# The second MLP's first product by Strassen's seven block products, its weights loaded and summed again in every token block

### What does this kernel compute?

```python
def _moe_ref(x, w_in, w_out, a, b):          # first MLP, 1536 x 512 -> 2048 -> 512
    h = x @ w_in
    P = a[0] + a[1] * h + a[2] * h * h + a[3] * h * h * h
    Q = 1.0 + np.abs(b[0]) * np.abs(h) + np.abs(b[1]) * h * h
    return ((P / (Q + 1e-06)) @ w_out).astype(np.float32)

def _moe2_ref(x, w_in, w_out):               # second MLP, 1536 x 512 -> 2048 -> 512
    h = x @ w_in
    g = h * (1.0 / (1.0 + np.exp(-1.702 * h)))
    return (g @ w_out).astype(np.float32)

def reference(q, k, v, ...):                 # q, k, v: 2 x 8 x 768 x 64, float32
    x = attention(q, k, v)                   # softmax over 4 sink keys and a window of 128
    x = x.transpose(0, 2, 1, 3).reshape(1536, 512)
    return _moe2_ref(_moe_ref(x, ...), ...)
```

### What does the change do?

In the second MLP the feature tiles are taken in pairs, eight pairs in each token block. The 512 x 256 block of weights of a pair and the 512 x 512 block of tokens are each seen as 2 x 2 blocks. `h` of the pair is formed from seven block products (Winograd's form of Strassen's scheme) in place of eight. Each is 2 x 3 matmuls whose moving operand has 256 tokens, so a pair has 42 matmuls of 256 columns in place of 24 of 512. The operands of four of the seven are sums of blocks. POOL makes those of the weights (`wi_sums`), and it makes those of the tokens for the first block; DVE makes them for the others. All seven blocks are then split, high on ACT, low on POOL for the weights and for the first token block, low on DVE for the other token blocks. As the split sums take more room than the weights, the first product's weights are loaded from DRAM again for each token block, one pair at a time (512 KB), summed and split again. The second product's weights stay. Five adds on DVE and a copy of p1 on ACT join them; p2, p3, p7 and p4 accumulate in banks that already hold p1, p5, p6 and p6 + p7. `down` is done for a pair at a time, after the next pair's seven products. The first MLP's order is kept, with the preparation of the first two pairs put into its last token block; its output is copied out unsplit by ACT.

```diff
+    HALF = 256
+    PAIR = FT // 2
+    ALL_PAIRS = TB * PAIR
+    A11, A12, A22, S1, S2, S3, S4 = range(7)
+    B11, B21, B22, T1, T2, T3, T4 = range(7)
+    assert KT == 4 and N == 2 * HALF and DM == N
...
+            def load_wi(q):
+                slot = q % 2
+                if q < 2:
+                    sp.wait_ge(w_lo, FT - 1 + q)
+                else:
+                    sp.wait_ge(wi_lo, q - 1)
+                for i in range(2):
+                    sp.dma_start(stage[:, slot, i * N:(i + 1) * N].rearrange("p (k m) -> p k m", m=P),
+                                 w_up[1][2 * (q % PAIR) + i]).then_inc(wi_loaded[slot], 16)
+            def load_wo(f):
+                if f < 2:
+                    sp.wait_ge(h_ready, LAST)
+                else:
+                    sp.wait_ge(wo_lo, f - 1)
+                sp.dma_start(wo_st[:, f % 2, :], w_down[1][f]).then_inc(wo_loaded[f % 2], 16)
...
+            def wo_low(f):
+                pool.wait_ge(wo_loaded[f % 2], 16 * (f // 2) + 16)
+                pool.wait_ge(wo_hi, f + 1)
+                g.tensor_tensor(W[:, 1, f, LO, :], wo_st[:, f % 2, :], W[:, 1, f, HI, :].bitcast(F32), ALU.subtract).then_inc(wo_lo, 1)
...
+            def wi_sums(q):
+                slot, done = q % 2, 4 * q
+                pool.wait_ge(wi_loaded[slot], 32 * (q // 2) + 32)
+                if q < 2:
+                    pool.wait_ge(h_ready, LAST + (11, 14)[q])
+                else:
+                    pool.wait_ge(p4_done, q - 1)
+                a11, a12, a21, a22 = (stage[:, slot, i * HALF:(i + 1) * HALF] for i in range(4))
+                s1, s2, s3, s4 = (WS[slot][:, i, :] for i in range(4))
+                g.tensor_tensor(s1, a21, a22, ALU.add).then_inc(ws_made, 1)
+                g.tensor_tensor(s3, a11, a21, ALU.subtract).then_inc(ws_made, 1)
+                pool.wait_ge(ws_made, done + 1)
+                g.tensor_tensor(s2, s1, a11, ALU.subtract).then_inc(ws_made, 1)
+                pool.wait_ge(ws_made, done + 3)
+                g.tensor_tensor(s4, a12, s2, ALU.subtract).then_inc(ws_made, 1)
+            def wi_low(q):
+                slot = q % 2
+                hi, lo = (WR[:, slot, j, :, :, :].rearrange("p i k m -> p (i k m)") for j in (HI, LO))
+                pool.wait_ge(wi_hi, 3 * q + 2)
+                g.tensor_tensor(lo[:, 0:N], stage[:, slot, 0:N], hi[:, 0:N].bitcast(F32), ALU.subtract)
+                g.tensor_tensor(lo[:, N:N + HALF], stage[:, slot, 3 * HALF:], hi[:, N:N + HALF].bitcast(F32), ALU.subtract)
+                pool.wait_ge(wi_hi, 3 * q + 3)
+                g.tensor_tensor(lo[:, 3 * HALF:], WS[slot][:, :, :].rearrange("p i c -> p (i c)"), hi[:, 3 * HALF:].bitcast(F32),
+                                ALU.subtract).then_inc(wi_lo, 1)
...
+            def product(o, q, wi, xi, fresh):
+                xs = XS[(q // PAIR) % 2]
+                slot = q % 2
+                for i in range(2):
+                    last = three(o[:, 0:HALF], WR[:, slot, HI, wi, i, :], WR[:, slot, LO, wi, i, :], xs[:, HI, xi, i, :],
+                                 xs[:, LO, xi, i, :], fresh and i == 0, False, skip=True)
+                return last
+            def p_1(q):
+                pe.wait_ge(wi_lo, q + 1)
+                if q == 0:
+                    pe.wait_ge(xs_lo0, 4)
+                    pe.wait_ge(top_ready, LAST + FT - 1)
+                else:
+                    if q % PAIR == 0:
+                        pe.wait_ge(xs_lo, 4 * (q // PAIR))
+                    pe.wait_ge(c11_used, q)
+                product(a_bank, q, A11, B11, True).then_inc(p1_done, 1)
+            def p_6(q):
+                if q == 0:
+                    pe.wait_ge(top_ready, LAST + FT)
+                else:
+                    pe.wait_ge(c_ready, q)
+                product(c_bank, q, S2, T2, True).then_inc(p6_done, 1)
+            def p_5(q):
+                if q == 0:
+                    pe.wait_ge(seed_used, LAST + FT)
+                else:
+                    pe.wait_ge(c_ready, q)
+                product(b_bank, q, S1, T1, True).then_inc(p5_done, 1)
+            def p_2(q):
+                pe.wait_ge(p1_copied, q + 1)
+                product(a_bank, q, A12, B21, False).then_inc(p2_done, 1)
+            def p_7(q):
+                pe.wait_ge(m16_ready, q + 1)
+                product(c_bank, q, S3, T3, False).then_inc(p7_done, 1)
+            def p_3(q):
+                pe.wait_ge(n15_ready, q + 1)
+                product(b_bank, q, S4, B22, False).then_inc(p3_done, 1)
+            def p_4(q):
+                pe.wait_ge(c22_ready, q + 1)
+                product(c_bank, q, A22, T4, False).then_inc(p4_done, 1)
+            def down_pair(q):
+                t, p = q // PAIR, q % PAIR
+                pe.wait_ge(g2_hi, q + 1)
+                pe.wait_ge(g2_lo, q + 1)
+                if t == 0:
+                    pe.wait_ge(wo_lo, 2 * p + 2)
                 for j in range(4):
...
+                    if p == 0:
+                        if t == 0:
+                            pe.wait_ge(y_taken, 4 * (TB - 1) + j + 1)
+                        else:
+                            pe.wait_ge(out_taken[j % 2], 2 * (t - 1) + j // 2 + 1)
+                    for i in range(2):
+                        f = 2 * p + i
+                        last = three(y_bank[j][:, :], G2[q % 2][:, HI, i, j * P:(j + 1) * P], G2[q % 2][:, LO, i, j * P:(j + 1) * P],
+                                     W[:, 1, f, HI, :], W[:, 1, f, LO, :], f == 0, f == FT - 1)
+                    if q == ALL_PAIRS - 1:
+                        last.then_inc(y_last, 1)
+                if q < ALL_PAIRS - 1:
+                    last.then_inc(y2_done, 1)
+            def pair_step(t, p, q):
+                p_1(q)
+                p_6(q)
+                if q == 0:
+                    p_2(q)
+                    p_7(q)
+                    down(FT - 2, LAST + FT - 2, TB - 1, (0, 1))
+                    p_5(q)
+                    down(FT - 2, LAST + FT - 2, TB - 1, (2, 3))
+                else:
+                    p_5(q)
+                    p_2(q)
+                    p_7(q)
+                p_3(q)
+                p_4(q)
+                if q == 0:
+                    down(FT - 1, LAST + FT - 1, TB - 1)
+                else:
+                    down_pair(q - 1)
...
+            def take_x2(t):
+                act.wait_ge(y_done, (t + 1) * FT)
+                for j in range(4):
+                    sc.activation(plain[t][:, j, :, :], y_bank[j][:, :].rearrange("p (b r) -> p b r", b=B), ACT.Copy).then_inc(y_taken, 1)
...
+            def wo_high(f):
+                act.wait_ge(wo_loaded[f % 2], 16 * (f // 2) + 16)
+                act.wait_ge(y_done, LAST + f + 1)
+                sc.activation(W[:, 1, f, HI, :], wo_st[:, f % 2, :], ACT.Copy).then_inc(wo_hi, 1)
...
+            def wi_high(q, part):
+                slot = q % 2
+                hi = WR[:, slot, HI, :, :, :].rearrange("p i k m -> p (i k m)")
+                if part == 0:
+                    act.wait_ge(wi_loaded[slot], 32 * (q // 2) + 32)
+                    if q < 2:
+                        act.wait_ge(h_ready, LAST + (11, 14)[q])
+                    else:
+                        act.wait_ge(p4_done, q - 1)
+                    sc.activation(hi[:, 0:N], stage[:, slot, 0:N], ACT.Copy).then_inc(wi_hi, 1)
+                    sc.activation(hi[:, N:N + HALF], stage[:, slot, 3 * HALF:], ACT.Copy).then_inc(wi_hi, 1)
                 else:
+                    act.wait_ge(ws_made, 4 * q + 4)
+                    sc.activation(hi[:, 3 * HALF:], WS[slot][:, :, :].rearrange("p i c -> p (i c)"), ACT.Copy).then_inc(wi_hi, 1)
...
+            def xs_high(t, part):
+                hi = XS[t % 2][:, HI, :, :, :].rearrange("p i k c -> p (i k) c")
+                r = (slice(0, 4), slice(4, 6), slice(6, 10), slice(10, 14))[part]
+                src = (plain[t][:, :, 0, :], plain[t][:, 2:4, 1, :],
+                       *(XT[t % 2][:, i:i + 2, :, :].rearrange("p i k c -> p (i k) c") for i in (0, 2)))[part]
+                if part == 0:
+                    if t == 0:
+                        act.wait_ge(h_ready, LAST + 7)
+                    elif t == 1:
+                        act.wait_ge(xs_lo0, 4)
+                        act.wait_ge(wo_lo, FT)
+                    else:
+                        act.wait_ge(p4_done, PAIR)
+                    act.wait_ge(y_taken, 4 * t + 4)
+                elif part == 2:
+                    if t == 0:
+                        act.wait_ge(xt_made0, 4)
+                    else:
+                        act.wait_ge(xt_made, 4 * t)
+                sc.activation(hi[:, r, :], src, ACT.Copy).then_inc(xs_hi, 1)
...
+            def take_out(t, i):
+                act.wait_ge(y2_done, PAIR * (t + 1))
+                if t:
+                    act.wait_ge(out_stored[i], 16 * t)
+                sc.activation(outs[i][:, :], y_bank[i][:, :], ACT.Copy).then_inc(out_taken[1], 1)
...
```

(266 more changed lines are left out.)

230 lines of the change are left out of this document (100 added, 130 removed).

### Where does the old version spend its time?

One profiled execution on the slowest core, in us unless ns is written; L12 is line 12 of the kernel. 1 busy time (PEld: TensorE's weight loads), 2 busy tenths in 40 slices (PEclk: granted clock), 3 DMA queues, 4 the chain that ended last, 5 costly groups with the idle time before them and its releaser, 6 DMA issues.

```text
span 667.2 us, 9393 instructions
## 1 busy us (share of the span) xinstructions
PE 648.9 (97%) x3240; PEld 532.9 (80%) x3240; DVE 407.3 (61%) x860; ACT 365.6 (55%) x732; POOL 154.2 (23%) x246
## 2 busy tenths in 40 slices
PE   5899999999999999999999999999999999999998
PEld 4688888878888788888788888888888888878886
DVE  6788988688888988888988863222232222222222
ACT  4798898788886666667888874111111111111112
POOL 5468666544440000000244443000000000000000
PEclk9799999999999999999999999999999999999999
DMA  5733353132221000000122230000010000000001
GB/s 121 177 84 72 90 113 102 33 95 95 95 95 32 0 1 1 0 1 0 33 94 96 95 101 26 0 1 1 0 64 0 1 1 0 32 32 1 0 1 63
DMA packets 64046, 30.88 MB, mean 46 GB/s; under 512 B 41856, under 2 KB 58240, under 8 KB 64000
## 3 DMA queue, kind: packets, MB, share of 16 engines
q1 hardware_dynamic: 63184, 30.10, 16.0%
q10 hardware_dynamic: 816, 0.20, 0.1%
HBM read 26.61 MB, written 3.15 MB: 45 GB/s over the span
## 4 chain that ended last, share of the span: by engine, by line
PE 84%; DVE 6%; ACT 3%; issue 3%; POOL 2%; SPq 1%; DMA 1%; ACTq 1%; DVEq 0%; POOLq 0%
PE bank L443 27%; PE bank L445 26%; PE bank L444 26%; PE bank L494 1%; POOL probs L397 1%; DVE probs L853 1%; DVE PT L838 1%; PE bank L456 1%; PE bank L495 1%; DVE X L982 1%; ACTq L221 1%; POOL v_pad L412 1%; SPq L221 1%; DMA out_dram<-den 1%; SPq L267 1%
## 5 line engine op out<-in xcount | busy, mean ns | idle before, releaser
L443 PE MATMUL bank<-X,W 128*128 128x512 f32 x384 | 151.0, 393 | 0.0
L445 PE MATMUL bank<-X,W 128*128 128x512 f32 x384 | 150.7, 392 | 0.0
L444 PE MATMUL bank<-X,W 128*128 128x512 f32 x384 | 149.9, 390 | 0.0
L956 DVE TENSOR_TENSOR bank<-vm,bank 128x512 f32<-128x512 f32 x48 | 33.4, 696 | 185.8 <-ACT vm L761 185.8
L761 ACT ACTIVATE vm<-bank 128x512 f32<-128x512 f32 x48 | 28.9, 601 | 204.1 <-PE bank L445 204.1
L386 POOL TENSOR_TENSOR W<-stage,W 128x512 fp32r<-128x512 f32 x64 | 81.7, 1298 | 211.4 <-ACT W L641 211.4
L444 PEld LDWEIGHTS bank<-X,W 128*128 128x128 f32 x384 | 72.2, 188 | 16.6
L445 PEld LDWEIGHTS bank<-X,W 128*128 128x128 f32 x384 | 72.0, 188 | 16.5
L443 PEld LDWEIGHTS bank<-X,W 128*128 128x128 f32 x384 | 72.1, 188 | 15.9
L443 PE MATMUL bank<-G,W 128*128 128x512 f32 x192 | 76.0, 396 | 2.0 <-DVE G L920 1.1
L443 PE MATMUL bank<-W,G 128*128 128x512 f32 x192 | 76.1, 397 | 1.0 <-DVE den L964 1.0
(11 more groups left out here) (103 smaller groups left out, 1190.4 us busy)
## 6 DMA issues: line engine op xcount, KB each, us to landing
stage<-in_moe_w_in_dram SPq DMA_DIRECT2D x32, 256.0 KB, 2.7
stage<-in_moe_w_out_dram SPq DMA_DIRECT2D x32, 256.0 KB, 3.0
q_nat<-in_q_dram SPq DMA_DIRECT2D x48, 64.0 KB, 2.2
k_nat<-in_k_dram SPq DMA_DIRECT2D x48, 64.0 KB, 2.1
v_nat<-in_v_dram SPq DMA_DIRECT2D x16, 192.0 KB, 3.2
out_dram<-h SPq DMA_DIRECT2D x5, 256.0 KB, 2.1
out_dram<-den SPq DMA_DIRECT2D x5, 256.0 KB, 2.2
v_ex<-v_sp SPq DMA_DIRECT2D x4, 128.0 KB, 3.9
```

Source lines behind the costliest of these rows:

```text
L443: pe.matmul(o, wh, mh, start=start, stop=False, skip_group_check=skip)
L444: pe.matmul(o, wh, ml, start=False, stop=False, skip_group_check=skip)
L445: return pe.matmul(o, wl, mh, start=False, stop=stop, skip_group_check=skip)
L956: ve.tensor_tensor(gate_bank[f % 2][:, :], vm[:, f % 2, :], h_bank[f % 2][:, :], ALU.mult).then_inc(g_ready, 1)
```

### How long did it take before?

| | |
|---|---|
| three timed runs | 669.58 us (668.74 to 669.65) |
| the profiled execution's own time, and its span | 669.33 us, 667.2 us |
| PE busy, matmuls | 648.9 us (97%), 3240 |
| PEld busy (weight loads, beside the matmuls) | 532.9 us (80%) |
| DVE busy | 407.3 us (61%) |
| ACT busy | 365.6 us (55%) |
| POOL busy | 154.2 us (23%) |
| DMA, moved | 30.88 MB, mean 46 GB/s |
| PE's share of the chain that ended last | 84% |

### What was expected?

The prediction took only PE to count in the second MLP. It summed 669.6 - 11 + 2.4 + 3 + 1 = 665 us, less part of the allowances, to 663.5 us, with a range of 656 to 673 us.

### Did it help?

New time over old: 0.9956, so close to no change.

The changed kernel took 666.50 us, the median of six runs (664.32 to 668.84), against 669.32 us for the kernel before. The ratio is 0.9956, with a 95% interval of 0.994 to 0.9971, so the change made it a little faster. The profiled execution took 664.45 us, with a span of 662.0 us.

The account below looks back on a forecast made before the run.

Parts of the forecast that it names:

- The gain of the narrow matmuls: Second MLP on PE: a pair's 42 matmuls of 256 columns take 5.04 us against 5.50, gaining 0.46, 11 in all.
- The adds between the products: Second MLP: adds of about 0.45 us lie between products of 0.72 us; 0.1 us a pair lost, 2.4 in all.
- The rival: Second MLP: each of seven products restarts PE 0.1 us late, 17 us lost, some 677 us; chance of slower 0.15.
- The switch from the first MLP: Start of the second MLP: p6 and p7 wait for the last tile's rational, with new copies on ACT; 3 us lost.
- The token splits at two blocks: Second MLP, two block boundaries: DVE's token splits may delay m16, 0.5 us each, 1 us in the sum.
- The only price of DVE in the prediction: Second MLP: half of DVE's 0.696 us for 512 columns, with some fixed part, gives about 0.45 us an add, estimated.
- POOL's own price: Second MLP: POOL's sums and splits, 2,816 columns a pair at 1298 ns for 512, take 7.1 of some 10.5 us.
- the allowances: Second MLP: 2.4 us for adds, 3 for the switch, 1 for token splits, called ceilings; less part of them, 663.5 us.

### Why was the prediction right on the time, and which term was mis-sized?

The change gained 2.8 us in the first comparison (666.50 against 669.32) and 2.2 us in the second (666.79 against 668.94). The prediction was 663.5 us, with 656 to 673, and said faster; of the 6 us that it forecast less than half came. The main cause of the outcome: narrower matmuls give PE 11.3 us, and 6.7 us of that are given back because DVE's preparation of the next token block, slowed by POOL, twice holds up an add that PE waits for. Another 2.8 us go at the switch from the first MLP, and about 2 us to TensorE's clock, which falls at such waits in some executions. With the same work in another place the kernel took 657.67 us.

**The gain of the narrow matmuls, forecast as 0.46 us a pair and 11 us in all: right.** The 42 matmuls of 256 columns take 5.07 to 5.10 us where nothing holds them, against 5.50 us for the 24 of 512. That is 0.42 us a pair, with the adds' pauses in it. An eighth of the columns would have been 0.69 us. What is missing is the fixed part of each matmul: 0.120 us is more than half of 0.229. The 24 matmuls of `down`, which the sum left as they were, took 5.47 or 5.60 us by turns against 5.59, 0.05 us less on average; why stays open. Ten pairs in a row take 106.2 us against 110.9 before, so 24 pairs gain 11.3 us.

**The adds between the products, allowed 0.1 us a pair: right.** One matmul a pair starts 0.19 us after the one before in place of 0.12, at 441.49 us of the changed kernel's trace for one. It is the pause behind the first matmul of p4, the product that the prediction named as the tightest. The rival, that each of the seven products restarts late (its terms add up to 678 us, not to the 677 stated), didn't come about.

**The switch from the first MLP, allowed 3 us: the size right, the place wrong.** It was to be p6 and p7 waiting for the last tile's rational, the first MLP's activation. PE lost 0.3 us there. It lost 0.6 and 1.9 us in the second and third pair, where p2 waits for ACT's copy of p1. So that the size came out is luck. In the third pair ACT was late by a wait of 3.98 us for POOL's weight sums, behind which that copy stands in its order. With POOL's weight sums and splits left out, both stalls were gone.

**The token splits at two blocks, allowed 0.5 us each: this term was mis-sized, by seven times.** The wait was foreseen, DVE's splits ahead of m16; the loss is 3.4 us each. The 0.5 us have no working. The only price of DVE in the prediction is 0.696 us for 512 columns, a group in which DVE had one operand in PSUM and POOL was idle; the operations in question have both operands in SBUF beside a POOL that is over 85% busy. Two sums and a split before m16 take 1.78, 1.12 and 3.37 us. With POOL's sums and splits left out they take 0.68, 0.69 and 1.22 us, and PE doesn't wait. With DVE's low parts left out PE doesn't wait either. With the splits moved to pairs in which no sums stand before them, the kernel took 9.1 us less than the changed one beside it. So two things together make the loss: POOL slows DVE, and DVE's order puts 6.2 us of work, due only at the next block, ahead of an add that PE needs now. POOL's own price had the same gap: forecast as 7.1 us a pair, its work takes about 9.1 us (76.95 of 90 us in pairs of 10.6).

The Trainium skill states the mechanism, on its page "SBUF — State Buffer", in the section "Who interferes with whom": a DVE instruction with two SBUF inputs contends with a GpSimd instruction that reads SBUF, and one with at most one SBUF input, outside DVE's 2-port modes, doesn't. The traces agree: the adds with one operand in PSUM (m16, 0.41 to 0.43 us with POOL busy and with POOL idle) keep their time, and the token sums and splits don't.

**A term that was not in the sum: the clock.** In a profiled execution of the changed kernel of 668.02 us, the granted clock was 0.77 from 433 to 448 us and 0.89 from 524 to 540 us, so at the lower level (1.2 GHz) for part of both, the first time within PE's wait and the second time just behind it. It cost 3.9 us beyond the waits. Another execution, of 664.45 us, kept 1.00 through the same waits. Of the sixteen runs of the changed kernel, the two with a mean clock of 1.0 took 664.45 and 664.32 us, and the other fourteen, at 0.987 to 0.995, took 665.74 to 669.18. The kernel before, which has no such wait, was at 0.995 in some runs too: in its trace the clock is 0.66 from 20 to 30 us, in attention, and in the trace of 668.02 us too. None of its thirteen runs beside the experiments was lower, while ten of the sixteen of the changed kernel were at 0.987 to 0.992. That these ten lost their clock at the waits is likely, but the mean alone doesn't tell where; only the one trace does.

**Gains that were not in the sum.** Before, PE waited 1.4 us at one block boundary of the second MLP, where one `down` took 4.18 us in place of 2.80, because DVE had two output tiles to copy into and waited for their stores. The change has four, and that wait is gone. The change also took two waits out of the first MLP, one at each of its block boundaries, of 0.8 us each by the starts of the matmuls. The trace of before at the first of them:

```profile
224.64 2.48 DVE L982 TENSOR_TENSOR X<-bank,X 128x512 fp32r<-128x512 f32 x4 [0.27 <-ACT X L777]
...
231.18 0.68 DVE L920 SCALAR_TENSOR_TENSOR G<-bank,G 128x512 fp32r<-128x512 f32 x1
...
232.01 0.47 PE L443 MATMUL bank<-G,W 128*128 128x512 f32 x1 [0.56 <-DVE G L920]
```

DVE split four tiles of the block just finished, went on without a break, and so came late to the split of `G` that PE needed. With ACT copying these tiles unsplit, DVE doesn't have that work and PE doesn't wait. It is the same fault as that of m16, in the kernel before.

The two first traces add up: 667.2 - 11.3 (pace) - 1.4 (output tiles) - 1.5 (the first MLP's boundaries) + 0.3 + 0.6 + 1.9 (the switch) + 6.7 (m16) = 662.5 us, and 662.0 was measured; 0.3 us of what is left is attention, which ended earlier in the second trace. So the change's own gain is 4.9 us where the clock holds. The timed medians are 2.2 to 2.8 us apart, as the timed runs of the changed kernel had less clock than its first trace. The sum of the prediction, 665 us before part of the allowances was taken off, came within 1.5 us of 666.50. That is in part luck: 5.7 us too little for m16 and some 2 us for the clock that it didn't have stand against 1.5 us too much for products and adds, 1.2 us of `down`, and the 2.9 us of waits that the change took away.

### What carries over to other kernels?

A saving of some 10 us on the engine that binds is as large as a few waits of 3 us that come with it. So look at every operation that stands ahead, in its engine's order, of one the binding engine waits for, and put work that is due later behind it, in portions that fit the slack. Price an operation from a row with the same operand places and the same neighbour: token sums and splits with two SBUF operands on DVE beside a busy POOL cost 1.6 to 2.8 times what they cost alone here, and the split of `G`, which met POOL at other places, 1.1 times. The extra is what is left of the neighbour's operation, so a long operation on one engine is a long wait for the other. Shorter operations on POOL would be the next thing to try; no run here did. And count a wait of PE of some 3 us at more than its length, since the clock may fall at it.

### What did the hardware show that was not expected?

A DVE operation with two SBUF operands of 512 columns took 0.68 us with POOL idle, and 1.11, 1.22 or 1.78 us beside it. With 1024 columns it took 1.22 us alone, and 1.36, 2.31 or 3.38 us. The two engines don't slow each other in proportion, they take turns by whole operations: in the changed kernel's first trace each of the 117 operations from 396 us on (DVE's with two SBUF operands) that started while one of the other engine had more than 0.14 us to go ended 0.10 to 0.19 us before that one's end plus its own time alone. The 102 that started without one kept their time alone within 0.05 us, but for one behind two operations that the timeline lists as one. POOL pays in the same way: the same 512 column split took 1.27 us where DVE left it alone and 2.28 us where it started behind DVE's split of `G` (432.05 to 433.41 us, and 433.41 + 1.27 = 434.68, against an end at 434.57 us). For 1024 columns of POOL it was 2.40 and 2.80 us.

A wait of 3.1 us of PE came with the lower clock in one trace and not in the other, at the same place in the same program.
